# One stream of attention beside the network for tiles two and three, sink gathers on ScalarE, and stages at new places

**Profile.** The page is one execution under the profiler, slowest core; times in us unless marked ns, Lnnn a source line. Parts: engine busy times, 40 slices in busy tenths (PEclk is TensorE's granted clock), DMA queues, the critical chain, the costliest instruction groups (busy, mean ns, idle before and its releaser), DMA issues.

```text
span 687.0 us, 9190 instructions
## 1 busy us (share of the span) xinstructions
PE 668.2 (97%) x3218; PEld 544.7 (79%) x3219; DVE 261.0 (38%) x566; ACT 303.7 (44%) x699; POOL 282.1 (41%) x266
## 2 busy tenths in 40 slices
PE   8998999999899999999999999999999999999998
PEld 5787877787678788888887888888888888888886
DVE  5756455463556555554344231111211111211111
ACT  5877566665556565564455531112311122311122
POOL 5877456664545675364876720003310022300021
PEclk9999999999999999999999999999999999999999
DMA  5665142453313221233554520002320002300011
GB/s 136 178 175 138 50 128 75 123 162 89 110 54 85 72 78 62 62 107 108 141 165 124 153 62 0 1 1 61 99 70 1 1 15 62 126 28 1 0 31 62
DMA packets 66847, 54.90 MB, mean 80 GB/s; under 512 B 4656, under 2 KB 54192, under 8 KB 66800
## 3 DMA queue, kind: packets, MB, share of 16 engines
q1 hardware_dynamic: 66112, 53.91, 27.5%
q10 hardware_dynamic: 688, 0.39, 0.2%
HBM read 54.81 MB, written 3.15 MB: 84 GB/s over the span
## 4 chain that ended last, share of the span: by engine, by line
PE 85%; DVE 4%; ACT 3%; DMA 3%; issue 2%; POOL 2%; DVEq 0%; ACTq 0%
PE bank L623 25%; PE bank L625 24%; PE bank L624 24%; PE bank L679 4%; PE bank L646 2%; PE bank L661 2%; PE bank L647 1%; DMA weight_stage<-in_w_in 1%; DVE half_activated L877 1%; POOL weight_low_early L1142 1%; POOL weight_low_late L1142 1%; DMA weight_stage<-in_w_gate 1%; PE bank L715 1%; ACT weight_high_early L1027 1%; ACT half_activated L1034 1%
## 5 line engine op out<-in xcount | busy, mean ns | idle before, releaser
L1142 POOL TENSOR_TENSOR weight_low_early<-weight_stage,weight_high_early 128x512 fp32r<-128x512 f32 x122 | 160.1, 1319 | 295.3 <-ACT weight_high_early L1027 293.3
L887 DVE TENSOR_TENSOR g_full<-bank,half_activated 128x512 f32<-128x512 f32 x84 | 58.0, 691 | 246.4 <-PE bank L625 192.2
L623 PE MATMUL bank<-x_high,weight_high_early 128*128 128x512 f32 x324 | 130.7, 403 | 0.6 <-POOL weight_low_early L1142 0.6
L625 PE MATMUL bank<-x_high,weight_low_early 128*128 128x512 f32 x324 | 126.8, 391 | 0.0
L624 PE MATMUL bank<-x_low,weight_high_early 128*128 128x512 f32 x324 | 126.6, 391 | 0.0
L1045 ACT CAST g_high<-g_full 128x512 fp32r<-128x512 f32 x84 | 52.0, 619 | 103.7 <-DVE g_full L887 102.3
L1027 ACT CAST weight_high_early<-weight_stage 128x512 fp32r<-128x512 f32 x117 | 70.8, 616 | 41.5 <-PE bank L625 18.3
L892 DVE TENSOR_TENSOR g_low<-g_full,g_high 128x512 fp32r<-128x512 f32 x84 | 68.0, 810 | 44.6 <-ACT g_high L1045 44.5
L623 PE MATMUL bank<-g_high,weight_high_early 128*128 128x512 f32 x192 | 79.4, 414 | 0.0
L625 PE MATMUL bank<-g_high,weight_low_early 128*128 128x512 f32 x192 | 75.8, 395 | 0.0
L624 PE MATMUL bank<-g_low,weight_high_early 128*128 128x512 f32 x192 | 75.6, 394 | 0.0
(11 more groups left out here) (104 smaller groups left out, 1026.2 us busy)
## 6 DMA issues: line engine op xcount, KB each, us to landing
weight_stage<-in_w_mid SPq DMA_DIRECT2D x42, 256.0 KB, 2.7
weight_stage<-in_w_in SPq DMA_DIRECT2D x40, 256.0 KB, 2.8
weight_stage<-in_w_out SPq DMA_DIRECT2D x22, 256.0 KB, 2.7
weight_stage<-in_w_gate SPq DMA_DIRECT2D x18, 256.0 KB, 2.9
weight_stage<-in_w_val SPq DMA_DIRECT2D x18, 256.0 KB, 2.9
out<-out_stage SPq DMA_DIRECT2D x12, 256.0 KB, 2.1
k_raw<-in_kT SPq DMA_DIRECT2D x16, 165.0 KB, 3.1
q_raw<-in_qT SPq DMA_DIRECT2D x15, 128.0 KB, 3.3
```

The lines of the kernel that those rows point to most:

```text
L623: ten.matmul(dst, lhs[0], rhs[0], start=first, stop=False)
L625: return ten.matmul(dst, lhs[1], rhs[0], start=False, stop=last)
L887: vec.tensor_tensor(gfull[:, i, :], bk[:, :], half[:, i, :], ALU.max if net == 0 else ALU.mult).then_inc(sem["s_full"], 1)
L1142: gps.tensor_tensor(slot_low[slot], wstage[:, n % STAGES, :], slot_high[slot].bitcast(F32), ALU.subtract).then_inc(sem["s_weight_low"], 1)
```

**Starting point.**

- median of three timed runs: 687.18 us (685.43 to 688.42)
- the profiled execution's own time: 688.69 us
- its span: 687.0 us
- TensorE (PE) busy: 668.2 us, 97%
- VectorE (DVE), ScalarE (ACT), GpSimd (POOL) busy: 261.0, 303.7, 282.1 us
- mean granted clock of TensorE: 0.994 of full speed
- chain that ended last: PE 85%, DVE 4%, ACT 3%, DMA 3%, issue 2%, POOL 2%

**Task.**

```python
keep = (pos[None, :] < n_sink) | ((rel >= 0) & (rel < window))     # n_sink 4, window 128
scores = np.where(keep, scale * (q @ k.T), -1e9)
a = np.exp(scores - scores.max(-1)); a = a / (a.sum(-1) + 1e-9)
x = (a @ v)                                    # gathered to 1536 tokens x 512
h = x @ w_in                                   # 512 x 2048
g = np.where(h >= 1, h, np.where(h <= -1, 0.0, (h + 1) ** 2 / 4))
x = g @ w_out                                  # 2048 x 512
out = ((1 / (1 + np.exp(-(x @ w_gate)))) * (x @ w_val)) @ w_out2   # 512 x 1536, 512 x 1536, 1536 x 512
```

**Modification.** The attention of tiles two and three is ordered as one list, in which tile three's units begin 32 times 3.5 places after tile two's, whether or not the network's first tile has ended; places are counted from the start and no longer from each tile's begin. Before the last chunk of a network tile, the list is emptied up to the last stage of the next tile's attention, with whatever of the following tile lies between. The gathers of the sink probabilities of tile one are copies on ScalarE, as the later tiles' already were, and not on VectorE. The lags of some stages are other numbers.

```diff
--- before.py
+++ after.py
@@ -24,16 +24,17 @@
 FILLERS, LATER_FILLERS, FILLED_UNITS, FILL_BANK = 8, 3, 6, 5
 LAG = 2
 
-ALONE = dict(sum=3.6, scores=0, neg=0.5, exp=1, high_q=0.1, high_k=0.2, low_q=0.6, low_k=0.6, load=1.4, gather=1.9, turn_sinks=2.2, copy_sinks=3.5,
-             weigh_sinks=4.3, turn=2.1, copy=2.4, weigh=3.7, norm=4.6, turn_x=5.8, high_x=6, low_x=7.1, values=4.1, sinks=1.5)
-BESIDE = dict(sum=2, scores=0, neg=0.3, exp=1.2, high_q=0.5, high_k=-1.5, low_q=-1.85, low_k=1.55, load=6.2, gather=5.2, turn_sinks=5.8,
-              copy_sinks=7.5, weigh_sinks=8, turn=5, copy=5.1, weigh=8.1, norm=7.6, turn_x=10.5, high_x=9.8, low_x=10.7, values=10.6, sinks=9.9,
-              cut_sinks=-3.2, low_sinks=5.7, overlay=-0.8)
+ALONE = dict(sum=3.6, scores=0, neg=0.5, exp=1, high_q=0.2, high_k=0.2, low_q=0.6, low_k=0.6, load=1.4, gather=2.5, turn_sinks=2.7, copy_sinks=3.5,
+             weigh_sinks=4.3, turn=2.1, copy=2.7, weigh=3.7, norm=4.6, turn_x=6, high_x=6, low_x=7.1, values=5.1, sinks=1.6)
+BESIDE = dict(sum=2, scores=0, neg=0.3, exp=1.2, high_q=-0.5, high_k=-1.5, low_q=-1.85, low_k=1.55, load=6.2, gather=5.2, turn_sinks=5.8,
+              copy_sinks=6.5, weigh_sinks=8, turn=5.2, copy=5.1, weigh=8.1, norm=7.6, turn_x=10.3, high_x=8.8, low_x=10.7, values=10.6, sinks=9.9,
+              cut_sinks=-3.2, low_sinks=5.7, overlay=1.2)
 FIRST_STAGES, FIRST_CUTS = (8, 10, 12), (17, 21, 25, 29, 33)
 CUT_BESIDE, CUT_AFTER = 3, 2
+PACES = dict(tile1=3.5, tile2=3.5)
 LATER_ZEROS, LATER_SHARES = 13, 15
 
-PLACES_0 = dict(combine=1.8, high_g=3, low_g=5.4)
+PLACES_0 = dict(combine=2.8, high_g=3.6, low_g=5.6)
 PLACES_1 = dict(combine=0, high_g=3.6, low_g=6)
 
 
@@ -338,7 +339,7 @@
             self.cut_weights()
         while self.due and self.due[0][0] <= self.place:
             self.due.pop(0)[1]()
-        while self.beside and self.beside[0][0] <= self.place - self.begun:
+        while self.beside and self.beside[0][0] <= self.place:
             self.beside.pop(0)[2]()
 
     def up(self, net, t, f, kind, first=0, end=None):
@@ -421,7 +422,7 @@
         self.layout = {"S": [0, 4, 1], "T": [2, 6], "O": [3, 7], "X": [5]}
         self.down_banks = [4, 5, 6, 7]
         self.attended, self.cutter = False, "vector"
-        self.place, self.begun, self.beside, self.due, self.placed = 0, 0, [], [], set()
+        self.place, self.beside, self.due, self.placed = 0, [], [], set()
         early = self.attention(0, pace=1, **ALONE)
         early.append((.5, 1, lambda: self.add("later_masks")))
         early.append((LATER_ZEROS, 6, lambda: self.add("zero")))
@@ -444,11 +445,16 @@
         steps = [(net, t, f) for net in range(2) for t in range(geo.nt) for f in range(geo.chunks[net])]
         for net, t, f in steps:
             if net == 0 and f == 0:
-                if t + 1 < geo.nt:
-                    self.layout = {"S": [2], "T": [2], "O": [3], "X": [3], "up": [0, 1, 7] if t == 0 else [0, 1]}
-                    self.beside = self.attention(t + 1, pace=3.5, **BESIDE)
-                    self.begun = self.place
-                else:
+                if t == 0:
+                    self.layout = {"S": [2], "T": [2], "O": [3], "X": [3], "up": [0, 1, 7]}
+
+                    begin = self.place
+                    for later in range(1, geo.nt):
+                        pace = PACES[f"tile{later}"]
+                        self.beside += [(begin + x[0],) + x[1:] + (later,) for x in self.attention(later, pace=pace, **BESIDE)]
+                        begin += pace * sum(geo.job(j)[2] == later for j, _ in geo.units)
+                    self.beside.sort(key=lambda a: (a[0], a[3], a[1]))
+                elif t == geo.nt - 1:
                     self.layout = {"up": [0, 1, 2, 3]}
                     self.attended = True
             if (net, t) == (0, 0) and f < 2:
@@ -461,7 +467,7 @@
 
                 self.layout["up"], self.turn["up"] = [0, 1], 1
             if final:
-                while self.beside:
+                while any(x[3] == t + 1 for x in self.beside):
                     self.beside.pop(0)[2]()
             self.activate(net, t, f)
             waiting.append((net, t, f))
@@ -820,16 +826,6 @@
                     vec.tensor_tensor(probT[:, u % PTN, :].rearrange("p (n c) -> p n c", n=2),
                                       bank[order.bank[("turn", u)]][:, 0:P].unsqueeze(1).to_broadcast([P, 2, P]), shares[:],
                                       ALU.mult).then_inc(sem["s_probT_laid"], 1)
-                elif kind == "gather" and geo.job(at[0])[2] == 0:
-                    j, = at
-                    s, hb, t, b, qbs, k0 = geo.job(j)
-                    pair, h, sinks = geo.pair_of(j), hb % geo.per, geo.outside(qbs)
-                    own.wait_ge("s_exp", geo.last_unit(j) + 1)
-                    if pair >= 2:
-                        own.wait_ge("s_sinks_turned", pair - 1)
-                    vec.tensor_copy(psink[:, pair % 2, 0:len(sinks) * geo.per * SINKS].rearrange(
-                        "p (n h s) -> p n h s", h=geo.per, s=SINKS)[:, :, h, :],
-                                    prob[:, j % 2, sinks[0]:len(qbs), SINK]).then_inc(sem["s_gather"], 1)
                 elif kind == "cut_sinks":
                     pair, = at
                     rows, cols = len(geo.sinks_of(pair)[1]) * geo.per * SINKS, len(geo.sinks_of(pair)[1]) * P
@@ -944,13 +940,13 @@
                     high_q(*at)
                 elif kind == "high_k" and geo.job(at[0])[2] >= 1:
                     later_k(*at)
-                elif kind == "gather" and geo.job(at[0])[2] >= 1:
+                elif kind == "gather":
                     j, = at
                     s, hb, t, b, qbs, k0 = geo.job(j)
                     pair, h, sinks = geo.pair_of(j), hb % geo.per, geo.outside(qbs)
                     own.wait_ge("s_exp", geo.last_unit(j) + 1)
-                    own.wait_ge("s_sinks_turned", pair - 1)
-                    own.wait_ge("s_gather", geo.with_sinks(j) - 1)
+                    if pair >= 2:
+                        own.wait_ge("s_sinks_turned", pair - 1)
                     sca.copy(psink[:, pair % 2, 0:len(sinks) * geo.per * SINKS].rearrange(
                         "p (n h s) -> p n h s", h=geo.per, s=SINKS)[:, :, h, :],
                              prob[:, j % 2, sinks[0]:len(qbs), SINK]).then_inc(sem["s_gather"], 1)
```

**Outcome.** The kernel now needs 0.58% more time.

The kernel after took 692.33 us (median; 691.79 to 693.29), against 687.18 us (685.43 to 690.57) before: a ratio of 1.0058, with a 95% interval of 1.003 to 1.0086. By the ratio it is slower by about 4 us; the two medians differ by 5.2.

A forecast was written before the change was run, and what follows sets the result against it. It took TensorE to bound the kernel nearly everywhere, busy 668.2 of 687.0 us; 1 us at the start, 1 us of waits and clock, and 0.5 us for the gather made -2.5 us: 684.7 us, range 680.5 to 689.0.

The forecast's parts named there:

- the gap at the border: Border of the first two network tiles: TensorE's waits there, and idle time after it as tile three's attention starts from nothing.
- the 2 us counted at the border and the start: 1 us won at tile three's attention start, and 1 us from waits and clock together at the first two network tiles' border.
- the start's: Tile three's first attention units, idle time of 180 to 190 us: starting ahead of the border wins 1 us.
- the waits' and clock's: Border: waits of 0.35, 0.46 and 0.84 us and the lower clock following; 1 us won together.
- The prediction's way to the slow side: Emptied rest: tile three's units share one bank; four more 0.6 us waits, as much lost clock; 691.2 us; slower by over 0.5%: 0.18.
- The gather's 0.5 us: First tile: half of one 0.9 us wait for a gather on VectorE counted as won, ScalarE being busier there.
- the lags net nothing: Changed lags of some stages: put at nothing net in the forecast sum.

**Why the prediction was wrong.**

It forecast 684.7 us, between 680.5 and 689.0, with 2.5 us won: 1 us where tile three's attention starts, 1 us in the waits and the clock at the border between the first network's first two tiles, and 0.5 us for gathers taken from VectorE. The new lags it put at nothing net. The kernel took 692.33 us against 687.18, a ratio of 1.0058. Times of stretches are counted here in the network's groups of three matmuls, 816 in all, which come in the same order in every kernel. The border lies between the 112th and the 136th, and attention is done at the 248th.

**The main cause is the one stream for tiles two and three.** With the stream taken out again, and all lags and gathers kept, the kernel took 0.9991 of the time before; with the stream alone put into the kernel before (and one lag that came with it) it took 1.0048, at the same mean clock of 0.995. The stream moved tile three's units of attention six places against the network's chunks, which are eight places long (a place is one group of three matmuls in the order of steps). In the first and third group of heads ScalarE's copy of the turned, that is transposed, sink probabilities then stands behind a chunk's activation, which itself waits for VectorE, and TensorE waits 1.16 and 1.67 us for the bank that the copy frees. Before, the longest such wait was 0.41 us.

In the two stretches of 16 groups around these waits TensorE took 35.16 us, against 31.46 before and 32.25 without the stream. With three lags changed so that the copies stand ahead, it took 33.07, and the ratio fell from 1.0058 to 1.0027. That edit brought four other waits of 0.61 us, and the intervals of the two ratios overlap, so the share of the two waits in the whole loss is not settled. Against the runs with the same lags elsewhere they cost 2.1 to 2.9 us where they stand.

**The step that failed: what else an earlier start shifts was put at nothing.** The prediction counted the gap at the border and left out that every later stage of tile three changes its neighbours in the queues of ScalarE and VectorE. This missing term is the 2.1 to 2.9 us above. It could be read from the source: 112 places modulo 8 against the 118 places that the kernel before took, and the copy of the sinks one place behind the activation.

**Of the 2 us counted at the border and the start, the start's came and the waits' and clock's did not.** TensorE's idle time between groups 128 and 136, where tile three's first units run, fell from 2.41 to 1.01 us. In the rest of attention that is put into the order at once, between groups 112 and 120, it rose from 1.66 to 2.04 us: the scores and the probabilities of tile three share one bank there and wait in turn. The lower clock behind it stayed as long, a mean of 0.83 from 160 to 170 us before, and 0.90 and 0.93 in the 20 us from 160 after. From the border to the end of attention, leaving out the two stretches above, TensorE took 101.59 us, against 103.85 before and 103.43 without the stream. So in these profiles the stream does win about 2 us there, and the two waits took more.

The prediction's way to the slow side was four more waits in that shared bank and as much lost clock again, for 691.2 us. That the time came so close is luck, since this cost 0.38 us of idle time in the kernel as changed. It is real one place further on: with tile three begun one place earlier the border took 33.13 us against 28.09, and about 3.5 of the 5.0 us more are clock.

**The gather's 0.5 us came; that the lags net nothing was right as a sum only.** The wait of 0.9 us for a gather was 0.25 us, and 0.50 or 0.51 in four of the other kernels, which have the order of the kernel after up to the border. The wait of 1.88 us at 61 us became one of 1.50 us, and the lower clock from 60 to 70 us was in none of these five profiles. Up to group 72, at 117 us, those four were 1.69 to 2.08 us ahead of the kernel before, and the kernel after only 0.93 us: its clock had a mean of 0.96 from 20 to 60 us, where the others had 1.00. Then the lags gave it back near 119 us. VectorE's timeline of the kernel after shows how:

```profile
117.11 1.17 DVE L833 TENSOR_TENSOR values_sink_cut<-values_sink,values_sink_cut 16x256 fp32r<-16x256 f32 x1 [1.44 <-ACT values_sink_cut L1005]
118.31 0.69 DVE L883 TENSOR_TENSOR g_full<-bank,half_activated 128x512 f32<-128x512 f32 x1
118.92 0.41 DVE L826 TENSOR_TENSOR probT<-bank,share_of_columns 128x256 f32<-128x256 f32 x1
```

The copy that TensorE needs stands behind a wait for ScalarE, a cut of 1.17 us and the product of the network, which the new places put there. TensorE waits 1.77 us. With the old places of the network's stages the product stood ahead of these, and the wait became one of 1.40 us for the tokens' low part, at the same ratio of 1.0058. Without the stream the gain of the first tile and this loss cancel in time, at 0.9991.

**What is left, 0.9991 to 1.0027, is not settled.** Keeping tile three out of the emptied rest at the border did not win it (1.0042). Single profiles place only part of the loss: from the border to the end of attention they took 136.75 us in the kernel after, 135.68 without the stream and 135.74 with the copies ahead. The other 2.8 us between the ends of the first two lie where both have the same order, ahead of the border and behind attention.

The clock holds part of it. Its mean over the runs was 0.998 without the stream, where the kernel before had 0.995 on that chip, and 0.997 with the copies ahead, where the kernel before had 0.997 on its chip. Against runs of the kernel before at such a clock they were 1.3 and about 2 us slower. By this rough count less than 1 us is left, and the lags cost about 1 us. Why the clock was higher without the stream was not tried.

**What to carry to other kernels.**

When a stream of work beside another is started earlier, work out its new phase against the period of the other, for every stage and every engine's queue, before counting the gap that closes. A copy that frees a shared bank has to stand ahead of long work that waits for a third engine: here ScalarE stood idle for 1.78 us until VectorE let the activation start, at 200.88 us, and took the copy, whose input was there at 200.66, only behind it, at 201.63. Where the place of a stage is tuned, a wait that vanishes is a gain only when TensorE's progress, counted in its own matmuls, is ahead at the end of the stage and not only at that wait. Two stretches are compared only where they hold the same work, as attention's matmuls moved into the border here and made it look no shorter.

**What the runs showed of the hardware.**

The clock behind one and the same wait differed from execution to execution. Five kernels have the same order of instructions up to the border, and TensorE waited 1.77 to 1.79 us near 119 us in each. In three of them six of the matmuls behind it ran at the lower clock and took longer than 0.52 us, and groups 72 to 88 took 19.59 to 19.73 us; in two none did, and they took 18.28 and 18.31 us. Such a matmul in the kernel after, and one of the same kind without the stream:

```profile
121.86 0.63 PE L630 MATMUL bank<-x_low,weight_high_early 128*128 128x512 f32 x1
```

```profile
121.16 0.39 PE L625 MATMUL bank<-x_low,weight_high_early 128*128 128x512 f32 x1
```

The Trainium skill, page "TensorE: Matmul & The Clock Gate", section "What's actually happening", says that the number of matmuls at the lower clock varies between runs of one kernel; these traces agree, with six or none, though they are of five kernels that are the same up to there. In the same way one of these five, the kernel after, had a lower clock between 20 and 60 us, a mean of 0.96. So 1.3 us of a single profile can be chance, and a sum from one profile is no finer than that.

VectorE's cut of the sink values, which reads both operands from SBUF, took 1.17 us at 117.11 us where GpSimd was at work from 116.72 to 118.00 us. It took 1.16 or 1.17 us in the four other kernels with this order too. The same cut took 0.42 us in the kernel before, where GpSimd was idle until 117.17 us. GpSimd in the kernel after, and then VectorE and GpSimd in the kernel before:

```profile
116.72 1.28 POOL L1138 TENSOR_TENSOR weight_low_early<-weight_stage,weight_high_early 128x512 fp32r<-128x512 f32 x1
```

```profile
116.70 0.42 DVE L837 TENSOR_TENSOR values_sink_cut<-values_sink,values_sink_cut 16x256 fp32r<-16x256 f32 x1
```

```profile
117.17 0.74 POOL L1091 TENSOR_TENSOR q_cut<-q_raw,q_cut 64x256 fp32r<-64x256 f32 x1 [2.88 <-ACT q_cut L922]
```

Over the whole kernel g_low, which also reads two SBUF operands, rose from 810 to 880 ns in the mean, while x_low, which reads one from PSUM, stayed at 689 and 691 ns. The Trainium skill, page "GPSIMD Engine Reference", section "1. Specifications", says that GpSimd shares its SBUF interfaces with VectorE and contends with instructions that have two SBUF inputs. The trace agrees. No run here moved GpSimd's work by itself.
